# An attention and mixture-of-experts kernel: order of the high and low passes, and of the weight splits

## The diff under test

In `project`, `up` and `down` all passes whose stationary operand is a high part come first, and the wait for the low part stands behind them. In the loop the split of w2 of a run that starts at s+1 comes before the split of w1 of a run that starts at s+2. `STARTS`, which tells at which slot a run's splits are made, gets run 1 at slot 3 if it does not start at slot 2, wherever it really starts. y of slot 1 is stored ahead of that split, and SyncE issues a run's w1 once the w2 of the run before has landed.

```diff
@@ -537,6 +538,7 @@
 
             def load_w1(ex, run):
                 if run > 0:
+                    sp.wait_ge(ld_w2, 16 * run)
                     sp.wait_ge(raw_lo1, QUARTERS * (run + 1))
                     carry_waits(sp)
                 sp.dma_start(raw[:, 0:W1SZ].rearrange("p (c f) -> p c f", c=DC),
@@ -883,22 +885,27 @@
                 if i == 0:
                     pe.wait_ge(w_lo, part_out(s) + 1)
                 pe.wait_ge(g_hi_a, n + 1)
-                pe.wait_ge(g_ev, n + 1)
                 if n == 0:
                     pe.wait_ge(vs_ev, PAIRS)
                 elif s == 0:
                     pe.wait_ge(acc_a, i)
                     pe.wait_ge(acc_d, i)
+
+                def rows(a, t):
+                    return slice(a * TB + t * P, a * TB + (t + 1) * P)
+
                 for a in range(2):
                     at = WIN_SZ + (2 * s + a) * DM
-                    w_hi_f, w_lo_f = W_HI[:, at:at + DM], W_LO[:, at:at + DM]
                     for t in range(QT):
-                        tok = slice(a * TB + t * P, a * TB + (t + 1) * P)
-                        o = bank[:, ACC[t], :]
-                        first, final = s == 0 and a == 0, s == STEPS - 1 and a == 1
-                        pe.matmul(o, r32(g_hi[n % 2][:, tok]), r32(w_hi_f), start=first, stop=False)
-                        pe.matmul(o, r32(g_hi[n % 2][:, tok]), r32(w_lo_f), start=False, stop=False)
-                        mm = pe.matmul(o, r32(g_lo[n % 2][:, tok]), r32(w_hi_f), start=False, stop=final)
+                        g = r32(g_hi[n % 2][:, rows(a, t)])
+                        pe.matmul(bank[:, ACC[t], :], g, r32(W_HI[:, at:at + DM]), start=(s == 0 and a == 0), stop=False)
+                        pe.matmul(bank[:, ACC[t], :], g, r32(W_LO[:, at:at + DM]), start=False, stop=False)
+                pe.wait_ge(g_ev, n + 1)
+                for a in range(2):
+                    at = WIN_SZ + (2 * s + a) * DM
+                    for t in range(QT):
+                        mm = pe.matmul(bank[:, ACC[t], :], r32(g_lo[n % 2][:, rows(a, t)]), r32(W_HI[:, at:at + DM]),
+                                       start=False, stop=(s == STEPS - 1 and a == 1))
                 mm.then_inc(y_mm, 1)
 
             def route_turn(i, t, b):
@@ -1014,26 +1021,39 @@
                 between(2 * n + 1)
             H1, HT = (0, 1), (2, 3)
 
-            def up_products(base, quarters, halves):
-                for c in quarters:
+            def up_high(c, halves, base):
+
+                for a in halves:
+                    at = base + (c * F2 + a * 512)
+                    pe.matmul(bank[:, H1[a], :], r32(xsT_hi[:, c, :]), r32(W_HI[:, bass.ds(at, 512)]),
+                              start=(c == 0), stop=False)
+                    pe.matmul(bank[:, H1[a], :], r32(xsT_hi[:, c, :]), r32(W_LO[:, bass.ds(at, 512)]),
+                              start=False, stop=False)
+
+            def up_low(halves, base):
+                for c in range(DC):
                     for a in halves:
-                        for n, (x, w) in enumerate(((xsT_hi, W_HI), (xsT_hi, W_LO), (xsT_lo, W_HI))):
-                            mm = pe.matmul(bank[:, H1[a], :], r32(x[:, c, :]),
-                                           r32(w[:, bass.ds(base + (c * F2 + a * 512), 512)]),
-                                           start=(c == 0 and n == 0), stop=(c == DC - 1 and n == 2))
+                        mm = pe.matmul(bank[:, H1[a], :], r32(xsT_lo[:, c, :]),
+                                       r32(W_HI[:, bass.ds(base + (c * F2 + a * 512), 512)]),
+                                       start=False, stop=(c == DC - 1))
                 return mm
 
             def up_half(s, a, base):
-                return up_products(base, range(DC), (a,))
+                pe.wait_ge(xs_hi_v, s + 1)
+                for c in range(DC):
+                    up_high(c, (a,), base)
+                pe.wait_ge(xs_ev, s + 2)
+                return up_low((a,), base)
 
             def up(s):
                 run, base = run_of(pe, s)
-                pe.wait_ge(xs_ev, s + 2)
+                pe.wait_ge(xs_hi_v, s + 1)
                 pe.wait_ge(h1_ev, s + 1)
                 for c in range(DC):
                     pe.wait_ge(raw_lo1, QUARTERS * run + (c + 1))
-                    mm = up_products(base, (c,), range(HALVES))
-                mm.then_inc(h1_mm, 1)
+                    up_high(c, range(HALVES), base)
+                pe.wait_ge(xs_ev, s + 2)
+                up_low(range(HALVES), base).then_inc(h1_mm, 1)
 
             def transpose_h(s):
                 pe.wait_ge(h1_ev, s + 2)
@@ -1044,25 +1064,41 @@
                     if f % 4 == 3:
                         mm.then_inc(h1_t, 1)
 
-            def down_quarter(s, a, base):
-                pe.wait_ge(hT_ev, 2 * s + (a // 2 + 3))
-                for f in (2 * a, 2 * a + 1):
-                    for n, (h, w) in enumerate(((hT_hi, W_HI), (hT_hi, W_LO), (hT_lo, W_HI))):
-                        mm = pe.matmul(bank[:, 4, :], r32(h[:, f, :]),
-                                       r32(w[:, bass.ds(base + (W1SZ + f * DM), DM)]),
-                                       start=(f == 0 and n == 0), stop=(f == FC2 - 1 and n == 2))
+            def down_high(f, base):
+
+                at = base + (W1SZ + f * DM)
+                pe.matmul(bank[:, 4, :], r32(hT_hi[:, f, :]), r32(W_HI[:, bass.ds(at, DM)]),
+                          start=(f == 0), stop=False)
+                pe.matmul(bank[:, 4, :], r32(hT_hi[:, f, :]), r32(W_LO[:, bass.ds(at, DM)]),
+                          start=False, stop=False)
+
+            def down_low(s, a, base):
+                pe.wait_ge(hT_ev, 2 * s + (a + 3))
+                for f in range(a * (FC2 // 2), (a + 1) * (FC2 // 2)):
+                    mm = pe.matmul(bank[:, 4, :], r32(hT_lo[:, f, :]), r32(W_HI[:, bass.ds(base + (W1SZ + f * DM), DM)]),
+                                   start=False, stop=(f == FC2 - 1))
                 return mm
+
+            def down_first(s):
+
+                for a in range(2):
+                    pe.wait_ge(hT_hi_a, 2 * s + (a + 1))
+                    for f in range(a * (FC2 // 2), (a + 1) * (FC2 // 2)):
+                        down_high(f, 0)
 
             def down(s):
                 run, base = run_of(pe, s)
                 pe.wait_ge(y_ev, s + 1)
-                for a in range(QUARTERS):
-                    pe.wait_ge(raw_lo2, QUARTERS * run + (a + 1))
-                    mm = down_quarter(s, a, base)
-                mm.then_inc(h2_mm, 1)
+                for a in range(2):
+                    pe.wait_ge(hT_hi_a, 2 * s + (a + 1))
+                    for f in range(a * (FC2 // 2), (a + 1) * (FC2 // 2)):
+                        if f % 2 == 0:
+                            pe.wait_ge(raw_lo2, QUARTERS * run + (f // 2 + 1))
+                        down_high(f, base)
+                down_low(s, 0, base)
+                down_low(s, 1, base).then_inc(h2_mm, 1)
 
             pe.wait_ge(star_lo, CHUNKS // 2)
-            pe.wait_ge(xs_ev, 2)
             pe.wait_ge(h1_ev, 1)
             pe.wait_ge(g_v, NS)
             up_half(0, 0, 0)
@@ -1072,16 +1108,15 @@
             up_half(0, 1, 0).then_inc(h1_mm, 1)
             route_dots(NB - 1, O_BANK)
             transpose_h(0)
-            pe.wait_ge(xs_ev, 3)
             pe.wait_ge(h1_ev, 2)
             up_half(1, 0, 0)
             ranks(NB - 1, S_BANK[1])
             up_half(1, 1, 0).then_inc(h1_mm, 1)
             pe.wait_ge(y_ev, 1)
             pe.wait_ge(star_lo, CHUNKS)
-            for a in range(QUARTERS - 1):
-                down_quarter(0, a, 0)
-            down_quarter(0, QUARTERS - 1, 0).then_inc(h2_mm, 1)
+            down_first(0)
+            down_low(0, 0, 0)
+            down_low(0, 1, 0).then_inc(h2_mm, 1)
             transpose_h(1)
             pe.wait_ge(vals_v, 1)
             pe.wait_ge(l_ev, NB)
@@ -1090,10 +1125,10 @@
                                start=(t == 0), stop=(t == NT - 1))
             mm.then_inc(meta_mm, 1)
             pe.wait_ge(y_ev, 2)
-            for a in range(QUARTERS - 1):
-                down_quarter(1, a, 0)
+            down_first(1)
+            down_low(1, 0, 0)
             transpose_x(2)
-            down_quarter(1, QUARTERS - 1, 0).then_inc(h2_mm, 1)
+            down_low(1, 1, 0).then_inc(h2_mm, 1)
             pe.wait_ge(tab_v, 1)
             used = pe.value_load(tab[0:1, USED, 0:1], min_val=NT, max_val=NSLOT)
             up(2)
@@ -1334,14 +1369,14 @@
             with act.Fori(FILL, NSLOT) as s:
                 with act.If(s < used):
                     hT_high(s)
+                    there, run = starting_run(act, s + 1)
+                    with act.If(there > 0):
+                        high_w2(run())
                     there, run = starting_run(act, s + 2)
                     with act.If(there > 0):
                         high_w1(run())
                     with act.If(s + 1 < used):
```

(25 more changed lines are left out.)

## What the kernel has to compute

```python
def _moe_ref(x, w_in, w_out):                 # w_in 512x2048, w_out 2048x512
    h = x @ w_in
    g = np.where(h > 0.0, h, np.exp(np.minimum(h, 0.0)) - 1.0)
    return g @ w_out
...
    expert_idx = np.argmax(logits, axis=1)    # 8 experts
    ...
    for e in range(E):
        mask = expert_idx == e
        if not mask.any():
            continue
        h = np.maximum(x[mask] @ w1[e], 0.0)  # w1[e] 512x1024
        out[mask] = gate_w[mask, None] * (h @ w2[e])
```

## Baseline

| what | us |
|---|---|
| median of 3 runs | 580.61 |
| profiled execution, its own time | 580.92 |
| its span in the trace | 579.2 |
| TensorE busy in the span | 541.6 (94%) |
| VectorE, ScalarE, GpSimd busy | 306.2, 229.0, 117.6 |
| TensorE busy in 72 to 384 us (dense blocks) | 307.95 of 312 |
| TensorE busy in 460 to 500 us | 38.11 of 40, granted clock 0.96 |
| TensorE busy in 500 to 564 us | 64.00 of 64, granted clock 1.00 |
| TensorE's wait for GpSimd's w_lo parts in `hidden`, in total | 5.0 |
| its wait for g_lo in `project`, in total | 3.0 |
| run 1's weights, issue to landing, both issued from 411.1 us on | 14.6 |

### Its profile

How to read it: one execution, slowest core, us unless ns; L and a number is a source line. 1 busy time by engine, 2 the same in 40 slices (tenths; PEclk the granted TensorE clock), 3 DMA queues, 4 the chain that set the end, 5 groups by cost and what they waited for, 6 DMA issues and landing times.

```text
span 579.2 us, 11783 instructions
## 1 busy us (share of the span) xinstructions
PE 541.6 (94%) x3892; PEld 459.0 (79%) x3893; DVE 306.2 (53%) x648; ACT 229.0 (40%) x519; POOL 117.6 (20%) x227
## 2 busy tenths in 40 slices
PE   3776979999999999999999999999999999999994
PEld 3566768888888888888888898887778887788883
DVE  2647787545544454546444647757433584322542
ACT  4553444345453434444444344443022464111440
POOL 6146666210210000010000000000221221211111
PEclk9898999999999999999999999999999999899999
DMA  7999100213430102010200170010540418410000
GB/s 181 277 279 299 23 23 19 64 24 69 104 96 16 33 15 69 22 26 15 67 1 1 49 280 1 19 55 1 202 182 31 181 43 323 173 44 33 18 18 23
DMA packets 63500, 49.23 MB, mean 85 GB/s; under 512 B 46039, under 2 KB 52183, under 8 KB 63457
## 3 DMA queue, kind: packets, MB, share of 16 engines
q1 hardware_dynamic: 61056, 42.36, 24.4%
q0 software_dynamic: 2400, 6.30, 3.2%
HBM read 43.40 MB, written 6.82 MB: 87 GB/s over the span
## 4 chain that ended last, share of the span: by engine, by line
PE 79%; DVE 7%; ACT 5%; issue 4%; DMA 2%; ACTq 1%; DVEq 1%; POOL 0%; POOLq 0%; SPq 0%
PE bank L877 23%; PE bank L1021 11%; PE bank L1051 10%; PE bank L899 8%; PE bank L901 7%; PE bank L900 7%; PE bank L857 2%; PE bank L836 2%; PE bank L845 2%; PE bank L1042 2%; DMA raw<-in_moe_w 2%; PE bank L790 1%; PE bank L773 1%; DVE el L1419 1%; PE bank L908 1%
## 5 line engine op out<-in xcount | busy, mean ns | idle before, releaser
L899 PE MATMUL bank<-w_hi_parts,g_hi 128*128 128x512 f32 x192 | 79.1, 412 | 3.2 <-DVE g_lo L1426 3.0
L1419 DVE TENSOR_SCALAR el<-el 128x512 f32<-128x512 f32 x48 | 28.0, 583 | 101.3 <-ACT el L1174 101.3
L901 PE MATMUL bank<-w_hi_parts,g_lo 128*128 128x512 f32 x192 | 76.1, 396 | 0.0
L900 PE MATMUL bank<-w_lo_parts,g_hi 128*128 128x512 f32 x192 | 75.7, 394 | 0.0
L877 PE MATMUL bank<-x_hi,w_hi_parts 128*128 128x256 f32 x384 | 65.1, 292 | 5.6 <-POOL w_lo_parts L642 5.0
L1174 ACT ACTIVATE el<-bank 128x512 f32<-128x512 f32 x48 | 28.6, 596 | 85.8 <-PE bank L877 85.8
L877 PE MATMUL bank<-x_hi,w_lo_parts 128*128 128x256 f32 x384 | 62.2, 284 | 0.0
L877 PE MATMUL bank<-x_lo,w_hi_parts 128*128 128x256 f32 x384 | 62.1, 283 | 0.0
L877 PEld LDWEIGHTS bank<-x_hi,w_hi_parts 128*128 128x128 f32 x384 | 53.3, 190 | 9.1 <-POOL w_lo_parts L642 5.7
L636 POOL COPY kb<-kT 128x96 f32<-128x96 f32 x96 | 24.0, 293 | 163.0 <-PE bank L836 129.8
L1426 DVE TENSOR_TENSOR g_lo<-el,g_hi 128x512 fp32r<-128x512 f32 x48 | 37.5, 781 | 33.4 <-ACT g_hi L1180 33.2
(11 more groups left out here) (236 smaller groups left out, 922.2 us busy)
## 6 DMA issues: line engine op xcount, KB each, us to landing
raw<-in_moe_w SPq DMA_DIRECT2D x8, 2048.0 KB, 11.5
w_raw<-in_moe_w_in SPq DMA_DIRECT2D x8, 512.0 KB, 7.2
w_raw<-in_moe_w_out SPq DMA_DIRECT2D x8, 512.0 KB, 7.0
k_raw<-in_k SPq DMA_DIRECT2D x16, 192.0 KB, 3.1
v_raw<-in_v SPq DMA_DIRECT2D x8, 384.0 KB, 4.5
x_rows<-x SPq DMA_DIRECT2D x6, 512.0 KB, 2.9
q_raw<-in_q SPq DMA_DIRECT2D x44, 64.0 KB, 2.2
vwin<-in_v SPq DMA_DIRECT2D x32, 72.0 KB, 2.2
```

What stands on the lines that cost most here:

```text
L899: pe.matmul(o, r32(g_hi[n % 2][:, tok]), r32(w_hi_f), start=first, stop=False)
L900: pe.matmul(o, r32(g_hi[n % 2][:, tok]), r32(w_lo_f), start=False, stop=False)
L901: mm = pe.matmul(o, r32(g_lo[n % 2][:, tok]), r32(w_hi_f), start=False, stop=final)
L1419: dve.tensor_scalar(el[n % 2], el[n % 2], 1.0, -1.0, ALU.min, ALU.add).then_inc(e_min, 1)
```

## A guess before measuring

TensorE was taken to bound the kernel. Gains of 1.9 + 2.4 + 1.8 + 0.7 + 0.2 less a price of 1.5 made 5.5 us off 580.6, so 575.1 us, range 572.8 to 578.4; faster 0.87.

## Measured

The kernel now needs 0.57% less time.

Ten executions each, in turns: 578.94 us (575.96 to 581.91) after the change, 581.94 us (580.12 to 584.54) before. The ratio is 0.9943, with a 95% interval of 0.9915 to 0.9971: by the ratio 3.3 us faster, somewhere between 1.7 and 4.9 us; the two medians lie 3.0 us apart. The forecast was a gain of 5.5 us and a time of 575.1 us, with 578.4 us as the upper end of its range. The profiled execution took 575.96 us, the shortest of its ten, so its trace shows what the kernel does at its best and not at its median.

A forecast was written before the change was run, and what follows sets the result against it.

The forecast's parts named there:

- The stall at slot 7: Down products of slot 7 stood 1.89 us behind hT_lo, delayed by the w2 split; this should vanish, 1.9 us gained.
- slow matmuls: Products behind the stall at slot 7 took 7.42 us where their like take 5.62 us; 1.8 us should go.
- The last slot: Down products of slot 13 stood 2.67 us; only the wait for hT_hi, 0.25 us, was kept: 2.4 us gained.
- The first slots: Up products of slot 2 need no xsT_lo and one transpose comes half a microsecond nearer: 0.7 us gained.
- `project`: High parts first remove waits in the first block, but GpSimd's split ends the next wait there: 0.2 us gained.
- The price of the early split: At slots 2 to 4, VectorE's second split delays slot 4's high rows by about 1.3 us; 1.5 us taken off.
- The forecast's worst case: Run 1's w1 lands late; TensorE stands about 3 us at slot 2, 2 at slot 4: about 582.5 us; slower 0.04.
- The absolute time: Whole kernel: 5.5 us less than 580.6 us, so 575.1 us.
- The opening count: From 72 us to the end, TensorE stands still for about 6 us in all.

The follow-up runs named there:

- run 1: Not a follow-up kernel: a row of 128-token slots of one expert, beginning at slot 6; the change splits its weights at slot 3. No time of its own.
- run 2: Not a follow-up kernel: the row of one expert's slots after run 1; its w2 was requested at 476.88 us in the kernel before. No time of its own.

## Review

### Why the forecast was right in direction and too large

A run here is a row of 128-token slots of one expert, and the early split is the split of run 1's weights at slot 3, although the run begins at slot 6. The stretch is the time from the transposes of slot 0's rows to the end of the span.

The main cause of what was measured: putting an expert's w2 split ahead of the w1 split removed TensorE's wait at slot 7 and, with the high passes first, most of that at slot 13, worth 3.7 and 2.0 us in the trace. The kernel with that order of splits and neither the new passes nor the early split took 578.88 us against 581.94 us before, as much as the whole change gives. The early split gave back 3.2 us in the trace after the change and 5.7 us in another of the same kernel. With only that early split undone the kernel took 576.72 us beside 579.93 us, and in a second batch 577.19 us beside 579.63 us.

The forecast added 7.0 us of gains and took off 1.5 us. In the traces the gains came to 6.6 us and the price to 3.2 us.

**The stall at slot 7: right.** The forecast took 1.9 us of idle time and 1.8 us of slow matmuls behind it, 3.7 us. The slot went from 16.23 to 12.55 us, 3.7 us, and no later trace with the w2 split ahead of w1 has a wait in front of those down products. The forecast named the split in front of hT_lo; it did not name run 2's w2, which was requested at 476.88 us and took 8.99 us to land, and for which ScalarE waited 5.77 us before that split. The same reorder sends that load 8 to 10 us earlier where run 1 is split in its own slots (468.40 and 467.03 us in two such kernels). The 1.8 us of slow matmuls is not a fixed part of the stall: with the high passes alone the wait was 1.18 us and no slow matmuls came behind it.

**The last slot: right, a little large.** Forecast 2.4 us; the part behind slot 14's transposes went from 27.2 to 25.2 us. Of the wait 0.59 us stayed, where the forecast kept 0.25 us. With the splits reordered and the old order of passes, 1.12 us of the wait for hT_lo stayed, so the high passes first have a share in it. Alone they gave 0.9982 (0.9961 to 1.0002), for the down products then stand for y of the slot before (1.18 us at slot 7, 2.32 us in the last slot), which the same late split delays. To take the last slot's wait down to 0.59 us took both parts of the change.

**The first slots: about right.** Forecast 0.7 us at slot 2. The gain came elsewhere, 0.4 us at slot 0 and 0.5 us at slot 3, since products no longer wait for the low part of the rows.

**`project`: forecast 0.2 us, measured nothing.** The 3.0 us wait for g_lo went, the wait for GpSimd's w_lo parts grew from 5.0 to 5.9 us, and two traces that had nearly the same clock in the first 72 us, one with the old order of passes and one with the new, reached slot 0's transposes at 379.3 and 379.2 us.

**The price of the early split: this step failed.** The forecast said that "the second split on VectorE delays the high rows of slot 4 by about 1.3 us" and took 1.5 us. Its mechanism, VectorE reaching slot 4's rows late, was right, and its size was less than half of the 3.2 us measured. TensorE does not go to slot 4's up products next; it first transposes slot 5's rows into the PSUM bank that slot 4's occupy until both parts are stored. So xsT_lo (0.69 us) and the transposes stand in the chain too, TensorE was idle 1.45 us for it and 0.66 us more before the up products, and slots 4 to 5 and 5 to 6 took 9.15 and 13.54 us, against 6.93 and 12.55.

The price is measured against slots without a wait. Without the early split those two slots took 6.93 and 12.55 us in one trace, but two splits then fell into slot 5, and slots 7 to 9 lost 2.4 us by the same form of wait. Hence the stretch is nearly the same in the undisturbed traces, 195.3 and 195.0 us without the early split and 195.1 and 195.6 us with it. Those two with it come from the shortest executions of their batches. The one trace near the median of its batch, 579.84 us, has 197.7 us. That the gap of 2.4 to 3.2 us between the medians comes from such executions is likely and not shown.

**A rival was looked for in the wrong transfer.** The forecast's worst case was run 1's w1 landing late. It did not matter: ScalarE began its split at 419.59 us. (Run 1's w2 took 15.56 us and held ScalarE for 1.15 us, while VectorE was still at work ahead of it.) What landed late was 256 KB of rows. The early split also brings the request for run 2's w1 forward, to 428 to 429 us, within 0.7 us of the gather of slot 5's rows. Where the request went out first the rows landed 7 to 8 us after their issue; TensorE stood 2.81 us in one trace and 2.23 us in another, and in the first the clock fell behind it. The first lost 5.7 us in the two slots, the second 3.35 us, hardly more than the trace in which VectorE alone was late. So the late rows cost much only where the clock fell too. With that request held until the rows were there the kernel took 577.54 us, ratio 0.9923 (0.9895 to 0.9951), against 0.9943, 0.9963 and 0.9968 without the hold in other batches: a hint, with overlapping intervals. How many executions have the collision is not known, for only profiled ones show it: two of the three of this kernel did.

**The absolute time.** The forecast started from the median of three runs, 580.61 us. Over ten runs the kernel before took 581.94 us, and 1.3 us of the miss of 3.8 us is that. The other 2.5 us are the forecast gain of 5.5 us against the 3.0 us between the medians, and the price of the early split, 1.7 us too small, is the largest part that a trace shows. The opening count, that TensorE stands still for about 6 us in all from 72 us on, was low: it was not busy in 16.6 of 507.2 us, about 6 us of them after its last matmul. No term of the sum rests on that count.

What stays open: the medians of the kernel with the early split at slot 4 differ by 1.8 us between two batches (576.28 and 578.08 us), the gain from keeping run 2's request away from the gather rests on a comparison across batches, and what the median execution of the changed kernel does at slot 5 is known from one trace.

### What to carry to other kernels

Work that is moved earlier "because it will be needed" is not free on the engine that does it: run 1 begins only at slot 6, and the split did best where a whole slot of matmuls covered each half (576.41 us at slot 5 against 579.63 us at slot 3). Ask of every moved piece which transfer it releases, and what small transfer on the critical path will be issued within a microsecond of it. When a wait goes away, look at what the engine waited for behind it: here hT_lo hid y, and a reorder of the passes alone turned 4.6 us of waits for the one into 3.5 us of waits for the other.

### What the hardware showed that was not expected

**A small gather beside a large load took twice as long.** The gather of 256 KB took 3.30 us in the chain of the kernel before. Issued 0.67 us behind a 2 MB load it took 7.77 us and landed at 437.46 us, the load at 437.7 us. In two other traces with the same 0.67 us it took 6.91 and 6.65 us, and in the first of these it landed 1.1 us ahead of the load. Issued 0.46 us ahead of such a load it held nobody up, but that trace shows only that it took at most 7.4 us. The Trainium skill says in "DMA: Bandwidth & Descriptors", section "Queues, rings and completion order", that a DMA engine takes turns between the queues with work, a whole packet at a time. That the gather was not held until after the load agrees with it; that it ended only 0.2 to 1.1 us ahead of a load of eight times its bytes is more than I read there, and no run here shows where the time went.

**A short idle stretch can cost its own length again.** Behind 1.89 us of idle time the kernel before did 24 matmuls in 7.42 us instead of 5.62, with a granted clock of 0.50 from 495 to 498 us. Behind 2.81 us the granted clock was 0.50 from 439 to 442 us, the lower of TensorE's two levels, with matmuls 0.43 us apart. Behind 2.67 us in the last slot of the kernel before, and behind 2.23 us and 1.45 us in other traces, it stayed at 1.00; behind 2.68 us in the last slot of another execution, with the same products, it was 0.50 from 570 to 574 us. So in this range the length of the idle time does not tell whether the clock falls. The Trainium skill, "TensorE: Matmul & The Clock Gate", section "HAM oscillation — how this bites in real kernels", describes such falls behind waits for a transfer. The trace with the 2.81 us wait for rows agrees; here the clock also fell behind waits for VectorE, and the same place in the kernel has such a fall in one execution and not in the next.

**The first 70 us decide as much as the change.** The stretch began between 379.1 and 382.4 us in the traces, and the granted clock from 20 to 40 us was 0.91 in the earliest and 0.71 in the two latest. The same two traces, the earliest and the latest, were already 3.3 us apart at the same transposition in the attention part (68.04 and 71.34 us). That is as much as the gain. The granted clock is not all of it: traces with 0.91 began the stretch anywhere from 379.1 to 380.8 us. The stretch, measured from a common event in the trace, takes this part out. It does not take out all of the spread: three traces of the changed kernel have 195.1, 195.6 and 197.7 us, so one trace of each variant tells differences of a few us only when the waits in it are read as well.
